# Moving the low-part subtractions of the first expert's first half from before the tile table to behind it, and one of them from the pool engine to VectorE

### What is the reference?

```python
def _moe2_ref(x, expert_emb, tau, w1, w2):           # x: 4352 x 512 here
    xn = x / (np.linalg.norm(x, axis=-1, keepdims=True) + 1e-06)
    en = expert_emb / (np.linalg.norm(expert_emb, axis=-1, keepdims=True) + 1e-06)
    logits = xn @ en.T / tau
    expert_idx = np.argmax(logits, axis=1)
    ...
    gate_w = probs[np.arange(N), expert_idx]
    for e in range(E):                                # w1: 8 x 512 x 1024, w2: 8 x 1024 x 512
        mask = expert_idx == e
        h = np.maximum(x[mask] @ w1[e], 0.0)
        out[mask] = gate_w[mask, None] * (h @ w2[e])
    return out
```

### What does the change do?

The pool engine no longer writes the low part of quarter 0 before it waits for `routed`. VectorE no longer writes that of quarter 1 right after `routed`; it goes on to the tile table. Behind the table it waits until the pool engine has made its first two index copies (`gather_seq` at 2), and then writes the low parts of quarters 0 and 1, ahead of the low part of the first gathered tile (`copy_x(0, 0)`).

```diff
@@ block.gpsimd
             nc.gpsimd.tensor_tensor(norm[:, :], ssq[:, :], half[:, :], ALU.pow).then_inc(root_done, 1)
 
 
-            pool.wait_ge(we_hi_done, 1)
-            nc.gpsimd.tensor_tensor(we_lo[:, 0, 0:WQ], we_raw[:, 0, :], we_hi[:, 0, 0:WQ].bitcast(F32),
-                                    ALU.subtract).then_inc(we_lo_done, 1)
-
             pool.wait_ge(routed, 1)
             for t in range(TT):
                 pool.wait_ge(y_stored[t], Y_STORED[t])
@@ block.vector
                 copy_x(t + 2, i)
                 scale_y(t, i)
 
-            dve.wait_ge(we_lo_done, 1)
-            split_expert(1, 0)
-
             r.link(V.tensor_tensor(
                 te[:, :, :], iota_b[:, 0:TAB].rearrange("p (t e) -> p t e", e=1).broadcast_to([P, TAB, NE]),
                 ends[:, :].rearrange("p (t e) -> p t e", t=1).broadcast_to([P, TAB, NE]), ALU.is_ge))
@@
             r.link(V.tensor_scalar(tile_e[:, :], tile_e[:, :], last_rank[:, 0:1], None, ALU.min))
             r.add(V.tensor_copy(tile_ei[:, :], tile_e[:, :]))
             r.add(V.tensor_copy(tile_n[:, :], ends[:, NE - 1:NE]))
+            dve.wait_ge(gather_seq, 2)
+            for q in W1_QUARTERS:
+                split_expert(q, 0)
             copy_x(0, 0)
```

### What does the profiler show before the change?

How to read it: one execution, slowest core, us unless ns; L and a number is a source line. 1 busy time by engine, 2 the same in 40 slices (tenths; PEclk the granted TensorE clock), 3 DMA queues, 4 the chain that set the end, 5 groups by cost and what they waited for, 6 DMA issues and landing times.

```text
span 1347.6 us, 23660 instructions
## 1 busy us (share of the span) xinstructions
PE 1318.2 (98%) x6967; PEld 1090.8 (81%) x6968; DVE 631.4 (47%) x1331; ACT 527.6 (39%) x831; POOL 213.1 (16%) x321
## 2 busy tenths in 40 slices
PE   8999999999999999999999998799999999999997
PEld 7878788787887888888878887688888888888886
DVE  5366554554554645554543457743222273223521
ACT  2564535435435345345343352332122353223421
POOL 3110000000000000000000001443323353332432
PEclk9999999999999999999999998799999999999999
DMA  3632010100100100100000001452111183212211
GB/s 98 179 101 70 20 18 34 33 0 33 33 0 33 33 2 31 33 31 6 12 32 0 1 32 62 174 196 78 39 39 47 47 295 112 78 44 98 101 41 33
DMA packets 68931, 79.17 MB, mean 59 GB/s; under 512 B 45056, under 2 KB 46112, under 8 KB 68896
## 3 DMA queue, kind: packets, MB, share of 16 engines
q1 hardware_dynamic: 51600, 40.89, 10.5%
q0 software_dynamic: 9984, 28.34, 6.4%
q10 hardware_dynamic: 7312, 9.49, 2.1%
HBM read 60.33 MB, written 19.42 MB: 59 GB/s over the span
## 4 chain that ended last, share of the span: by engine, by line
PE 94%; DVE 3%; DMA 1%; issue 1%; ACT 1%; POOL 0%; ACTq 0%; SPq 0%; DVEq 0%; POOLq 0%
PE PS L635 28%; PE PS L619 27%; PE PS L726 16%; PE PS L752 15%; PE PS L737 2%; PE PS L708 1%; PE PS L497 1%; PE PS L525 1%; DVE sel_b L1348 1%; PE PS L567 1%; DMA x_tok<-in_x_dram 1%; PE PS L554 1%; PE PS L535 1%; PE PS L543 1%; DMA x_g<-moe_rows,gather_idx 0%
## 5 line engine op out<-in xcount | busy, mean ns | idle before, releaser
L1152 DVE TENSOR_TENSOR g_lo<-relu_g,g_hi 128x512 fp32r<-128x512 f32 (+1 forms) x144 | 95.4, 662 | 338.6 <-ACT g_hi L880 338.5
L867 ACT ACTIVATE relu_g<-PS 128x512 f32<-128x512 f32 (+1 forms) x144 | 82.7, 574 | 397.0 <-PE PS L619 384.3
L619 PE MATMUL PS<-xt_hi,win_hi 128*128 128x512 f32 (+1 forms) x576 | 217.9, 378 | 1.6 <-DVE xt_lo L1107 1.6
L635 PE MATMUL PS<-wout_hi,g_hi 128*128 128x512 f32 x544 | 217.0, 399 | 1.9 <-DVE g_lo L1152 1.9
L619 PE MATMUL PS<-xt_hi,win_lo 128*128 128x512 f32 (+1 forms) x576 | 217.4, 377 | 0.0
L619 PE MATMUL PS<-xt_lo,win_hi 128*128 128x512 f32 (+1 forms) x576 | 217.4, 377 | 0.0
L635 PE MATMUL PS<-wout_lo,g_hi 128*128 128x512 f32 x544 | 212.3, 390 | 0.0
L635 PE MATMUL PS<-wout_hi,g_lo 128*128 128x512 f32 x544 | 212.0, 390 | 0.0
L1160 DVE CUSTOM_DVE_ANT_0 junk<-y_sb,emb 128x512 bf16<-128x512 f32 x256 | 176.1, 688 | 8.1 <-DVE logit_blk L1160 2.9
L635 PEld LDWEIGHTS PS<-wout_hi,g_hi 128*128 128x128 f32 x544 | 102.2, 188 | 35.1 <-issue 12.1
L619 PEld LDWEIGHTS PS<-xt_hi,win_hi 128*128 128x128 f32 x576 | 108.3, 188 | 23.4 <-issue 2.4
(11 more groups left out here) (216 smaller groups left out, 1730.2 us busy)
## 6 DMA issues: line engine op xcount, KB each, us to landing
we_raw<-in_moe_w_dram SPq DMA_DIRECT2D x28, 1024.0 KB, 5.4
moe_rows<-y_sb ACTq DMA_DIRECT2D x32, 256.0 KB, 2.3
x_tok<-in_x_dram SPq DMA_DIRECT2D x30, 256.0 KB, 4.4
y_sb<-in_moe_w_in_dram POOLq DMA_DIRECT2D x8, 512.0 KB, 4.0
y_sb<-in_moe_w_out_dram POOLq DMA_DIRECT2D x8, 512.0 KB, 4.0
emb<-in_moe_expert_emb_dram SPq DMA_DIRECT2D x4, 512.0 KB, 4.9
x_g<-moe_rows,gather_idx POOLq DMA_INDIRECT x42, 3.5
gate_g<-gates,gather_idx POOLq DMA_INDIRECT x40, 2.3
```

The costliest lines, as they stand in the source:

```text
L619: last = nc.tensor.matmul(PS[:, f % 2, 0:n], w[:, c, f * P:(f + 1) * P], v[:, c, 0:n], start=(m == 0), stop=(m == 3 * CD - 1))
L635: last = nc.tensor.matmul(PS[:, YB + t, :], v[:, f % 2, t * P:(t + 1) * P], w[:, f, :], start=(f == 0 and m == 0), stop=(f == CF1 - 1 and ...
L867: nc.scalar.activation(relu_t[:, 0:n], PS[:, f % 2, 0:n], ACT.Relu).then_inc(relu_done, 1)
L1152: nc.vector.tensor_tensor(g_lo[:, f % 2, 0:n], g_full[:, 0:n], g_hi[:, f % 2, 0:n].bitcast(F32), ALU.subtract).then_inc(glo_done, 1)
```

### How fast was the old version?

| what | value |
|---|---|
| time, median of 3 runs | 1349.08 us (1348.82 to 1350.04) |
| profiled execution, its own time | 1349.55 us |
| its span | 1347.6 us |
| PE busy | 1318.2 us (98%) |
| VectorE busy | 631.4 us (47%) |
| ScalarE busy | 527.6 us (39%) |
| pool engine busy | 213.1 us (16%) |
| PE's share of the chain that ended last | 94% |
| granted TensorE clock, mean of the span | 0.99 |

### What was predicted before the run?

TensorE was taken to bound the kernel, so the first expert product's start counts: gather issued 4.3 us earlier, the same 7.64 us to the product, all behind relative to it, giving 1344.8 us, range 1343.4 to 1347.1.

### Did it help?

New time over old: 0.9955, so close to no change.

The changed kernel takes 1342.6 us (median of 5 runs, 1341.97 to 1343.12) against 1348.82 us (5 runs, 1348.19 to 1350.04) for the kernel before: 6.2 us less, ratio 0.9955 with a 95% interval from 0.9945 to 0.9966. The experiments further down are compared with 23 runs of the kernel before, median 1348.42 us.

The account below looks back on a forecast made before the run.

Parts of the forecast that it names:

- The pool engine's subtraction stalls the sel_b builds; without it they take 4.9 us and the index list comes 2.8 us earlier.: Selection-matrix builds ahead of the index list: 9.21 us would become some 4.9, the index list coming near 852.0.
- The index copy is freed of VectorE's subtraction and the gather is issued 4.3 us earlier.: Between index list and first gather: copy no longer slowed to 2.17 us, gather issued near 853.4 in place of 857.75.
- The two subtractions on VectorE, 4.6 us, end at 859.7, just before the gathered tile's low part is due.: VectorE behind the second index copy: subtractions from 855.1 to 859.7, low part due at 859.9, so they just fit.
- From the gather's issue to the first product it takes the same 7.64 us as before.: First gather's issue to first expert product: unchanged 7.64 us, so the product starts near 861.05 in place of 865.39.
- strongest way to the other side: Subtractions hold up the gathers and next expert's loads collide: first product 3 us later, 1352 us; chance of slower 0.03.
- All behind the first product is relative to it.: Everything after the first expert product shifts along with it, so some 4.3 us of gain remain at the end.

### Why was the prediction wrong in size and right in direction?

The main cause of the 6.2 us is that the first gather of token rows, on which the first expert product waits, was issued 4.54 us earlier (counted from the first sel_a build): 2.96 us because the builds of the selection matrices were no longer held up by the pool engine's subtraction, the other 1.58 us because the index copy was no longer held up by VectorE's. The prediction had this share. What it did not have is that the gathered rows came 1.43 us sooner after the issue (3.59 in place of 5.02 us), 1.16 us of it because the next expert's 1 MB load no longer ran beside the gather, and that TensorE's clock no longer fell. Together that made 5.98 us at the end of the span.

- *The pool engine's subtraction stalls the sel_b builds; without it they take 4.9 us and the index list comes 2.8 us earlier.* Right: 4.89 us, and 2.96 us earlier. Before, the pool engine's subtraction ran from 843.74 to 848.46, and the build that started at 844.0 took 5.67 us, where the largest took 1.35 without it. The Trainium skill says, in "SBUF — State Buffer", section "SBUF: two separate sides", that VectorE and the pool engine share a port pair under "an exclusive lock, not a bandwidth split", held for the whole instruction; it counts in VectorE's operations with two SBUF inputs when the pool engine's reads SBUF. The trace agrees: this build, with two inputs, stood still until the pool engine's subtraction was over.
- *The index copy is freed of VectorE's subtraction and the gather is issued 4.3 us earlier.* Right: the copy took 0.46 us in place of 2.17, the issue came 4.54 us earlier. With VectorE's subtraction alone moved behind the table, the copy took 0.46 us as well and the issue came 1.59 us earlier.
- *The two subtractions on VectorE, 4.6 us, end at 859.7, just before the gathered tile's low part is due.* They took 4.50 us, but with the gather landing sooner they no longer fit. The high part was ready at 857.57 and the low part started at 858.44, so up to 0.87 us is lost there. From transposes to product it took 2.99 us, 0.37 more than before, although the granted clock stood at 1.00 there, where it had fallen to 0.50. In the kernel before with the load held back, where the clock stood at 1.00 too and no subtraction was in the way, it took 2.16 us. So the place chosen for the two subtractions cost some 0.8 us of the gain.
- *From the gather's issue to the first product it takes the same 7.64 us as before.* This is the step that failed. It took 6.58 us. The term was carried over from rows in which a 1 MB load ran beside the gather, and the change moves exactly the subtraction that lets that load go. In the kernel before, with this load held back and nothing else changed, the gather's transposes came 3.86 us after its issue in place of 5.02, and the kernel took 1346.79 us against 1348.42. With both subtractions on VectorE ahead of the table, so that two loads were issued before the gather, the transposes came 6.28 us after its issue. The Trainium skill says in "DMA: Bandwidth & Descriptors", section "Issuing engines are not separate DMA queues", that transfers run on the same 16 DMA engines whichever engine starts them; these runs agree, with 5.02 us beside the load and 3.86 without it. The prediction had the loads in its strongest way to the other side, as a collision to come; it was one that went away.
- *All behind the first product is relative to it.* Nearly: the first tile's products took 5.57 us in place of 6.08. The granted clock, 0.50 behind an idle stretch of 3.6 us before, stayed at 1.00 behind 1.07 us. With the load held back in the kernel before, TensorE stood idle 2.31 us, the clock stayed at 1.00 and they took 5.54 us. With half of TensorE's dummy products in the changed kernel, so that the clock was at 0.50 until 861, they took 6.78 us, and the first product started at the same time.

The sum as measured: 4.54 for the issue, plus 1.43 for the landing, minus 0.37 between transposes and product, plus 0.51 for the first products, minus 0.13 behind them: 5.98 us in place of the forecast 4.3.

Neither half gives its share alone. VectorE's subtraction moved behind the table, with the pool engine's kept, takes 1345.01 us, 3.4 us less than before. Both subtractions on VectorE at the old place take 1348.63 against 1348.42, nothing, because the 2.96 us won at the index list were lost again to the held index copy and to two loads beside the gather. On top of the move, the change of engine is worth the rest, some 2.4 to 2.8 us (1345.01 - 1342.6, or 6.2 - 3.4).

### What carries over to other kernels?

When an operation is moved, list what its semaphore releases as well as what it occupies: here the end of a subtraction let a 1 MB load go, 0.55 us ahead of a small gather that everything else was waiting for. A stretch of time read from the old trace ("issue to use: 7.64 us") may be carried over only when what ran beside it stays the same. And two moves in one chain are not to be priced apart: a gain of 3 us at its head is worth nothing if the work that made room is put in front of the next small operation.

### What did the runs show of the hardware that was not expected?

A gather of 128 rows of 2 KB was usable 3.6 us after the start of its issue with no load beside it (3.86 where the issue itself took 1.34 us and not 1.09), 5.02 us with one load of 1 MB issued 0.55 us before it, and 6.28 us with two, issued 2.3 and 0.1 us before it. Pool engine operations on a single column took 2.1 to 2.3 us beside a VectorE subtraction of 128 x 2048 numbers, and 0.19 us at 862.38 in the kernel before, where VectorE stood idle. The issue of the second gather in the changed kernel took 2.88 us beside the second subtraction, where the other issues of such gathers in this stretch took 0.99 to 1.34. TensorE kept the granted clock of 1.00 after 2.3 us of idle time in the kernel with the load held back, and in the kernel before it fell behind 3.6 us. With both subtractions on VectorE ahead of the table it had fallen earlier in an idle stretch: TensorE stood idle from 856.5, and the window from 858 to 859 already shows 0.78. So the length of the idle stretch alone does not say when the clock falls, and these runs do not settle what does.
